# Two routed layers behind attention: row squares in transfers of 128 partitions, half tiles scored on both halves, first tables inside the branches

**Profiler page.** One profiled execution on the slowest core, in us unless ns is written; L12 is line 12 of the kernel. 1 busy time (PEld: TensorE's weight loads), 2 busy tenths in 40 slices (PEclk: granted clock), 3 DMA queues, 4 the chain that ended last, 5 costly groups with the idle time before them and its releaser, 6 DMA issues.

```text
span 1036.9 us, 25278 instructions
## 1 busy us (share of the span) xinstructions
PE 984.6 (95%) x6666; PEld 690.8 (67%) x6666; DVE 663.8 (64%) x2715; ACT 341.7 (33%) x1087; POOL 193.5 (19%) x406
## 2 busy tenths in 40 slices
PE   3999999998999999999999998999999999999993
PEld 2888888876756757674767675666757665676771
DVE  5788888866796877687767668545453445444332
ACT  3877777743132232222222222112221213112111
POOL 1122222321121122122121232201111101111011
PEclk9999999999999999999999999999999999999997
DMA  9976657764125515151515150365525245211100
GB/s 176 223 171 153 153 143 223 277 247 128 40 59 177 197 43 188 42 186 42 188 43 191 43 196 27 70 208 194 197 49 189 71 160 171 68 32 42 36 20 13
DMA packets 148576, 131.65 MB, mean 127 GB/s; under 512 B 96204, under 2 KB 121100, under 8 KB 146320
## 3 DMA queue, kind: packets, MB, share of 16 engines
q1 hardware_dynamic: 123136, 51.42, 21.6%
q10 hardware_dynamic: 17376, 57.75, 15.4%
q0 software_dynamic: 7984, 21.56, 6.0%
HBM read 102.52 MB, written 26.92 MB: 125 GB/s over the span
## 4 chain that ended last, share of the span: by engine, by line
PE 53%; issue 24%; DMA 11%; POOL 5%; DVE 4%; POOLq 1%; ACT 1%; SPq 1%; DVEq 0%; ACTq 0%
PE bank L1620 14%; PE bank L1630 13%; DMA bins<-q_in,sidx 10%; PE bank L1514 8%; PE bank L1566 5%; PE bank L1605 4%; PE bank L1742 4%; PE bank L1718 3%; POOL q_in L872 3%; POOL pad_p L815 2%; PE bank L1532 1%; DMA kv<-in_k_dram 1%; PE bank L1726 0%; POOL x_g L651 0%; DMA pay<-bins 0%
## 5 line engine op out<-in xcount | busy, mean ns | idle before, releaser
L1620 PEld LDWEIGHTS bank<-x_gt,w_sb 128*128 128x128 f32 x1856 | 211.8, 193 | 10.7 <-issue 8.1
L1620 PE MATMUL bank<-x_gt,w_sb 128*128 128x128 f32 x1856 | 215.8, 277 | 2.5 <-ACT x_gt L981 2.5
L1630 PE MATMUL bank<-w_sb,h_t 128*128 128x512 f32 x464 | 204.1, 593 | 1.5 <-ACT h_t L1043 1.5
L815 POOL TENSOR_TENSOR pad_p<-zeros 128x1 f32<-128x1 f32 x159 | 37.0, 233 | 767.2 <-DVE y_two L1415 229.9
L1630 PEld LDWEIGHTS bank<-w_sb,h_t 128*128 128x128 f32 x464 | 85.9, 190 | 98.8 <-issue 98.8
L1043 ACT ACTIVATE h_t<-bank 128x256 f32<-128x256 f32 x168 | 61.7, 383 | 248.0 <-PE bank L1620 233.7
L1279 DVE STREAM_TRANSPOSE x_st<-x_g 128x512 f32<-128x512 f32 x66 | 73.0, 1107 | 57.8 <-DMA pay<-bins 47.3
L1620 PEld LDWEIGHTS bank<-x_gt,kv 128*128 128x128 f32 x832 | 95.8, 195 | 6.9 <-issue 3.5
L1620 PE MATMUL bank<-x_gt,kv 128*128 128x128 f32 x832 | 97.5, 279 | 2.4 <-ACT x_gt L981 2.4
L1630 PE MATMUL bank<-kv,h_t 128*128 128x512 f32 x208 | 91.7, 593 | 0.0
L1080 ACT ACTIVATE y_two<-y_two 128x512 f32<-128x512 f32 x32 | 20.2, 631 | 192.9 <-DVE y_two L1415 153.0
(11 more groups left out here) (207 smaller groups left out, 1360.1 us busy)
## 6 DMA issues: line engine op xcount, KB each, us to landing
w_sb<-in_moe_w_dram ACTq DMA_DIRECT2D x18, 2048.0 KB, 9.1
kv<-in_moe_w_dram ACTq DMA_DIRECT2D x8, 2048.0 KB, 8.5
x_g<-bins SPq DMA_DIRECT2D x388, 32.0 KB
w_sb<-in_moe_w_dram SPq DMA_DIRECT2D x4, 2048.0 KB, 12.9
q_in<-in_q_dram SPq DMA_DIRECT2D x24, 256.0 KB, 3.8
kv<-in_k_dram SPq DMA_DIRECT2D x24, 256.0 KB, 4.4
kv<-in_v_dram SPq DMA_DIRECT2D x24, 256.0 KB, 3.5
kv<-in_moe_w_dram SPq DMA_DIRECT2D x2, 2048.0 KB, 13.0
```

The source lines that it names most:

```text
L815: return nc.gpsimd.tensor_tensor(pad_p[:, at:at + 1], zeros[:, 0:1], zeros[:, 0:1], ALU.add)
L1620: m_ = T.matmul(banks[k][:, f * P:(f + 1) * P], w1[:, c * FF + at:c * FF + at + P], x_gt[:, c, :], start=(c == 0), stop=(c == KC - 1))
L1630: m_ = T.matmul(banks[4][:, :], h_t[:, c, :], w2[:, c * DM:(c + 1) * DM], start=(c == 0), stop=(c == FC - 1))
```

**Timings so far.**

| what | value |
|---|---|
| median of 3 runs | 1038.77 us (1037.3 to 1039.06) |
| the profiled execution | 1038.48 us |
| its span | 1036.9 us |
| TensorE matmul busy | 984.6 us (95%) |
| TensorE weight load busy (overlaps) | 690.8 us (67%) |
| VectorE busy | 663.8 us (64%) |
| ScalarE busy | 341.7 us (33%) |
| GpSimd busy | 193.5 us (19%) |
| granted TensorE clock, mean | 0.992 |
| DMA, mean | 127 GB/s |

**Computes.**

```python
def _attn_ref(q, k, v, n_global, n_local):           # 8 global columns, window of 96
    scores = scale * np.matmul(q, k.transpose(0, 1, 3, 2))
    is_global = pos[None, :] < int(n_global)
    is_local = (rel >= 0) & (rel < int(n_local))
    dist = np.where(is_global & ~is_local, float(n_local), np.abs(rel))
    scores = np.where(is_global | is_local, scores - slopes * dist, -1e9)
    a = softmax(scores)
    return np.matmul(a, v)

def _moe_ref(x, w_gate, w_output_gate, w1, w2):       # first routed layer
    logits = x @ w_gate
    e_idx = np.argmax(logits, axis=1)
    gate_w = softmax(logits)[np.arange(N), e_idx]
    eom = 1.0 / (1.0 + np.exp(-(x @ w_output_gate)))
    for e in range(E):
        mask = e_idx == e
        ye = np.maximum(x[mask] @ w1[e], 0.0) @ w2[e]
        out[mask] = gate_w[mask, None] * eom[mask, e, None] * ye

def _moe2_ref(x, expert_emb, tau, w1, w2):            # second routed layer
    xn, en = x / (norm(x) + 1e-6), expert_emb / (norm(expert_emb) + 1e-6)
    logits = xn @ en.T / tau
    ...                                               # argmax, softmax weight, same two products
```

**Change tried.** Five edits come together. (1) A tile's rows are fetched in four transfers that write all 128 partitions (two for a half tile), where it were eight (four) that write 32; for this the split of the 512 columns changes, so each w1 is fetched in four transfers of rows of 4 KB, where it was one with 16 KB in one piece, and VectorE's transposition reads 32 neighbours where it read every fourth number. (2) In the first layer a half tile's output is put on both halves of the partitions, and each half is scored against four of the eight embeddings; ScalarE multiplies by the token's scale in its copy, and VectorE's addition of the two halves multiplies too. (3) The table of the first layer is made inside each branch of the attention, and VectorE reads the flag earlier. (4) The first k and q block are transposed (TensorE) and copied (ScalarE) before the branch, and not as its first instructions. (5) The general attention, which does not run with these inputs, gets the waits that go with this.

```diff
         def load_w(eng, at):
-            eng.dma_start(w1_bufs[at % BUFS], W1[at // E][at % E].rearrange("(p c) f -> p (c f)", c=KC))\
-                .then_inc(w1_ld[at % BUFS], 16)
+            for c in range(KC):
+                rows = W1[at // E][at % E].rearrange("(k c a) f -> c k a f", k=SQS, a=SQ)[c]
+                eng.dma_start(w1_bufs[at % BUFS][:, c * FF:(c + 1) * FF], rows).then_inc(w1_ld[at % BUFS], 16)
...
-        def square_rows(rows):
-            return rows.rearrange("(m b) f -> b m f", b=SQ)
+        def squares(rows):
+            return rows.rearrange("b (k f) -> k b f", k=SQS)
...
                 def load_x(at, low, high):
                     sp.wait_ge(L.t1, at)
-                    for k in range(SQS):
-                        cols = slice(k * P, (k + 1) * P)
-                        sp.dma_start(x_g[k * SQ:(k + 1) * SQ, 0:2, :], square_rows(low[:, cols])).then_inc(L.x_ld, 16)
-                        sp.dma_start(x_g[k * SQ:(k + 1) * SQ, 2:4, :], square_rows(high[:, cols])).then_inc(L.x_ld, 16)
+                    for m in range(SQS):
+                        rows = (low, high)[m // 2][m % 2 * SQ:(m % 2 + 1) * SQ, 0:DM]
+                        sp.dma_start(x_g[:, m, :], squares(rows)).then_inc(L.x_ld, 16)
                     load_pay(at, low, high)
                 def load_half(at, low):
                     sp.wait_ge(L.t1, at)
-                    for k in range(SQS):
-                        sp.dma_start(x_g[k * SQ:(k + 1) * SQ, 0:2, :], square_rows(low[:, k * P:(k + 1) * P]))\
-                            .then_inc(L.x_ld, 32)
+                    for m in range(SQS // 2):
+                        sp.dma_start(x_g[:, m, :], squares(low[m * SQ:(m + 1) * SQ, 0:DM])).then_inc(L.x_ld, 32)
                     load_pay(at, low, src[ZERO:ZERO + UNIT, :])
...
             act.wait_ge(s_flag, 1)
             fast = act.value_load(fast_i[0:1, 0:1], min_val=0, max_val=1)
+            copy_k(0, 0)
+            copy_q(0, 0)
             with act.If(fast > 0):
-                copy_k(0, 0)
-                copy_q(0, 0)
...
-                def high_sums(i):
+                def other_sums(i):
+                    act.wait_ge(L.sc, i + (1 + FIRST))
                     act.wait_ge(L.mm2, i + (1 + FIRST))
                     act.wait_ge(L.y, i + FIRST)
-                    nc.scalar.activation(tmp_b[0:UNIT, :], banks[4][UNIT:P, :], ACT.Copy).then_inc(L.yt, 1)
+                    if n == 0:
+                        nc.scalar.activation(tmp_b[UNIT:P, :], banks[4][0:UNIT, :], ACT.Copy, scale=scale[0:UNIT, :])
+                    nc.scalar.activation(tmp_b[0:UNIT, :], banks[4][UNIT:P, :], ACT.Copy,
+                                         scale=scale[UNIT:P, :]).then_inc(L.yt, 1)
...
             V.tensor_copy(fast_i[:, :], n_f[:, 6:7]).then_inc(s_flag, 1)
+            dve.wait_ge(s_flag, 1)
+            fast = dve.value_load(fast_i[0:1, 0:1], min_val=0, max_val=1)
...
             def squares_turned(rows):
                 return V.transpose(x_st[:, :, :].rearrange("p c (m b) -> p c m b", b=SQ),
-                                   rows[:, :, :].rearrange("p m (a c) -> p c m a", c=KC))
+                                   rows[:, :, :].rearrange("p m (c a) -> p c m a", a=SQ))
...
                 def y_half(i):
...
-                    chain(V.tensor_tensor(y_sb[0:UNIT, :], banks[4][0:UNIT, :], tmp_b[0:UNIT, :], ALU.add))
-                    V.tensor_scalar(y_sb[0:UNIT, :], y_sb[0:UNIT, :], scale[0:UNIT, :], None, ALU.mult).then_inc(L.y, 1)
+                    rows = P if n == 0 else UNIT
+                    V.scalar_tensor_tensor(out=y_sb[0:rows, :], in0=banks[4][0:rows, :], scalar=scale[0:rows, :],
+                                           in1=tmp_b[0:rows, :], op0=ALU.mult, op1=ALU.add).then_inc(L.y, 1)
...
-                    for e in range(E):
+                    for e in range(E // 2 if half else E):
                         t_ = V.tensor_tensor_reduce(dot_out[e], y_sb, emb[:, e * DM:(e + 1) * DM], 1.0, 0.0,
                                                     ALU.mult, ALU.add, dot[:, e:e + 1])
                     chain(t_)
                     dve.wait_ge(L.yc, i + (1 + FIRST))
                     neg = y_row[:, DM:DM + E]
-                    chain(V.tensor_tensor(neg, dot[:, :], emb_inv, ALU.mult))
+                    few = E // 2
+                    if half:
+                        issue(V.tensor_tensor(neg[0:UNIT, 0:few], dot[0:UNIT, 0:few], emb_inv[0:UNIT, 0:few], ALU.mult))
+                        chain(V.tensor_tensor(neg[0:UNIT, few:E], dot[UNIT:P, 0:few], emb_inv[UNIT:P, few:E], ALU.mult))
+                    else:
...
             with dve.If(fast > 0):
                 attention_steps(dve, step, early_work)
+                tables(0, layers[0], Chain(dve, s_tab_fast))
...
             slots0 = 0
             for n, L in enumerate(layers):
-                tables(n, L)
+                if n == 1:
+                    tables(n, L, link)
                 slots0 = experts(n, L, slots0)
...
             pe.wait_ge(s_flag, 1)
             fast = pe.value_load(fast_i[0:1, 0:1], min_val=0, max_val=1)
+            k_transposes(0, 0)
+            q_transposes(0, 0)
             with pe.If(fast < 1):
...
             with pe.Else():
-                k_transposes(0, 0)
-                q_transposes(0, 0)
                 attention_steps(pe, step, after_step)
```

More of the change, by code:

```diff
@@ L65, in attention_moe_moe @@
     SQS = P // SQ
-    X_DMAS = 16 * (2 * SQS + 2)
+    W1_DMAS = 16 * KC
+    X_DMAS = 16 * (SQS + 2)
     TILE_DMAS = 16 * (SQS + 1)
@@ L202, in attention_moe_moe @@
         s_iota = sem("s_iota")
+        s_tab_fast = sem("s_tab_fast")
+        s_tab_gen = sem("s_tab_gen")
         s_small = sem("s_small")
@@ L295, in general_loads @@
                 sp.wait_ge(vo_ld[j], 16)
+                if j == 0:
+                    sp.wait_ge(k_ps, 1 + FIRST)
+                    sp.wait_ge(q_ps, 1 + FIRST)
                 if j > 0:
@@ L358, in general_act @@
         def general_act(act):
+            act.wait_ge(k_done, since(1))
+            act.wait_ge(q_done, since(1))
             with act.Fori(0, B) as b:
@@ L649, in early_tiles @@
             for e, (rows, at) in enumerate(((x_g, first_pay), (x_g1, EARLY))):
-                for k in range(SQS):
-                    pool.dma_start(rows[k * SQ:(k + 1) * SQ, :, :],
-                                   square_rows(bins[n][e * CAP:e * CAP + P, k * P:(k + 1) * P])).then_inc(x_tile[n], 16)
+                for m in range(SQS):
+                    pool.dma_start(rows[:, m, :], squares(bins[n][e * CAP + m * SQ:e * CAP + (m + 1) * SQ, 0:DM]))\
+                        .then_inc(x_tile[n], 16)
                 pool.dma_start(pay[:, bass.ds(at, 1), :].rearrange("p o c -> p (o c)"),
@@ L984, in load_emb @@
             def load_emb():
-                act.dma_start(emb, expert_emb.rearrange("e d -> (e d)").partition_broadcast(P)).then_inc(s_emb_ld, 16)
+                half = E // 2
+                act.dma_start(emb[0:UNIT, :], expert_emb.rearrange("e d -> (e d)").partition_broadcast(UNIT))\
+                    .then_inc(s_emb_ld, 16)
+                for at, es in ((0, slice(half, E)), (half * DM, slice(0, half))):
+                    act.dma_start(emb[UNIT:P, at:at + half * DM],
+                                  expert_emb[es, :].rearrange("e d -> (e d)").partition_broadcast(UNIT))\
+                        .then_inc(s_emb_ld, 16)
             def first_copy():
@@ L1011, in emb_squares @@
             def emb_squares(es):
-                act.wait_ge(s_emb_ld, 16)
+                act.wait_ge(s_emb_ld, 48)
                 for e in es:
@@ L1122, in _ @@
                         next_copy(i + 1)
-                        high_sums(i)
+                        other_sums(i)
                         if n == 0:
@@ L1300, in x_turn, with tables @@
                 squares_turned(x_g).then_inc(L.t1, 1)
-            def tables(n, L):
+            def tables(n, L, link):
                 dve.wait_ge(L.counts, 1)
@@ L1348, in experts @@
                 dve.wait_ge(L.table, 1)
-                STEP_LINKS = 13 if n == 0 else 19
+                STEP_LINKS = 14 if n == 0 else 19
                 at, no = 0, 0
@@ L1363, in chain, with gate_weights @@
                     dve.wait_ge(L.link, STEP_LINKS * at + no)
-                def gate_weights(i, e, row):
+                def gate_weights(i, e, row, half):
                     if n == 1:
@@ L1395, in gate_weights @@
                                                      in1=g_tmp4[:, 1:2], op0=ALU.add, op1=ALU.mult))
-                    V.reciprocal(scale[:, :], g_tmp4[:, 2:3]).then_inc(L.sc, 1)
+                    if half:
+                        issue(V.reciprocal(scale[UNIT:P, :], g_tmp4[0:UNIT, 2:3]))
+                        V.reciprocal(scale[0:UNIT, :], g_tmp4[0:UNIT, 2:3]).then_inc(L.sc, 1)
+                    else:
```

(26 more changed lines are left out.)

**Predicted.** TensorE, busy for 95% of the span, was taken to bound the kernel. Terms of -5.5, -2.5, -1, +1 and -0.5 us summed to -8.5 us, 1030.3 us, raised to 1031.5 us; 8 in 10 between 1026 and 1037.5.

**After the run.** Run time went up by 18.5%.

The kernel became much slower: 1229.38 us median against 1038.63 us, a ratio of 1.1845 (95% interval 1.183 to 1.1861). The profiled execution has a span of 1226.3 us.

What follows compares the result with a forecast made beforehand.

Steps and rivals of the forecast that it cites:

- TensorE bounds the kernel, only its waits can be won: Whole kernel: TensorE is busy for 95% of the span and no matmul goes, so only its waits can be won.
- w1's four issues: ScalarE, first layer: four issues for one of 0.35 us delay each change of expert about 1 us, mostly covered; +1 us.
- My strongest way to be slower: Branch entered 3 us later, four issues hold up the ReLU 1 us at some 12 expert changes: 1046 us; slower 0.08.
- Fewer transfers per tile help: First tiles of each layer: with the tables inside the branch, shortens two waits for rows, 4.9 us in all; together -2.5 us.
- The table inside the branches: First tiles of each layer: with fewer transfers per tile, shortens two waits for rows, not to zero; together -2.5 us.
- k and q ahead: Start: k and q are transposed while TensorE would otherwise enter the branch; -1 us.
- My doubt: Start, first scores at 17.04 us: if entering the branch costs as much after the transposes as before, little is gained.
- Half tiles: First layer: VectorE saves some 2.7 us per half tile, so all TensorE waits for scores should vanish; -5.5 us.
- A shorter end of the last tile: End of the last tile: it gets shorter; -0.5 us.

**Why the prediction was wrong.**

I forecast 1031.5 us, 0.7% faster; measured were 1229.38 us, 18% slower. The main cause is the shape of the new transfers. Each of w1's four has a source whose slowest dimension has 4 entries, and it runs on a quarter of the 16 DMA engines: while w1 moved alone the DMA share was 0.26 at 100 GB/s, and mostly 4 of its packets were in flight, where the weights before had moved at a share of 0.94 and 322 GB/s. One w1 of 2 MB took 28 us, where it had taken about 7 us. ScalarE, which issues these transfers, stood in the issues for some 12 us at a change of expert, the next ReLU came late, and TensorE waited 101.0 us in 14 waits for it. At the start of the first layer SyncE stood in its issues in the same way, and TensorE waited another 16.4 us for weights and 19.3 us for a tile's rows. With w1 and the rows of x fetched in transfers over 32 partitions, and every other edit kept, the kernel took 1035.4 us. With 2 entries in place of 4 it took 1513.86 us (one run), at a share of 0.13, 50 GB/s and 2 packets in flight.

The Trainium skill has this rule, in DMA: Bandwidth & Descriptors, section "Why a DMA increments its semaphore by 16 and not by 1": a transfer gets the largest number of engines up to 16 that divides the slowest dimension (other than 1) of both its access patterns. By that rule w1's transfers get 4 engines, with two entries 2, and over 32 partitions 16; the trace agrees, with w1's packets mostly 4, 2 and 14 to 17 at a time and DMA shares of 0.26, 0.13 and 0.91. I read the diff as "four transfers of all 128 partitions", looked at the destination, and not at how the source was nested.

Point by point:

- **TensorE bounds the kernel, only its waits can be won.** Right for gains, and blind to losses: an engine that is busy 95% of the time can still be made to wait 150 us more. And the lower clock (0.924 where it was 0.992) came with 39.2 us more of busy time, a cost that the prediction has no term for.
- **w1's four issues: +1 us, since one took 0.35 us.** This is the step that failed. I priced issues by their count, at the old duration, and took the transfer behind them for as fast as before. The four took 6.38 us and the unchanged one behind them 5.49 us. Repairing w1 alone won 144.6 us. With both fetches repaired the four issues took 2.2 us. The timeline before was also misread: in it the ReLU starts after the issue, but it waited for TensorE and not for the issue. My strongest way to be slower, a ReLU held up at some 12 changes of expert, was the right place; I gave it 1 us each, and at the twelve where the wait was over 3 us it was 8.0 us on average.
- **Fewer transfers per tile help: part of -2.5 us.** Wrong. The new form of the rows of x alone in the old kernel made it 0.3% slower (1040.93 us), and putting the old form back in the changed kernel won 35.8 us.
- **The table inside the branches: the rest of -2.5 us.** Right in kind, and too small: alone it won 4.5 us (1033.34 us). The waits for a tile's rows went from 4.9 to 1.6 us.
- **k and q ahead: -1 us.** Right in kind, too small: 2.6 us alone (1035.22 us). My doubt was that entering the branch would cost as much behind the transposes as before them. It did not: the first scores began at 14.38 us where it was 17.04 us.
- **Half tiles: -5.5 us.** Wrong in sign: alone this edit cost 5.1 us (1042.92 us). I took the sum of all waits for scores for the loss of half tiles, and the work taken off VectorE for the gain. Taking work off VectorE did not bring that gain: the waits for scores grew from 5.8 to 7.8 us. What the rows show of why: a faster half tile starts the fetch of the weights sooner, 0.2 us behind the scatter of its rows where it was 0.7 to 1.0 us, and GpSimd is held by that scatter 8.2 to 8.7 us where it was 3.1 to 6.1 us; full tiles pay with two more small instructions; and the embeddings come in three transfers, for which TensorE waits 4.0 us. In the profiled executions the waits in all grew by only 0.5 us and the busy time by 2.6 us, with a lower clock behind the wait for the embeddings. How the 5.1 us divide among these stays open: moving ScalarE's use of the embeddings later changed nothing (1042.74 us), since the wait came back 8 us later, and a kernel in which the scatter keeps its lead was not tried.
- **A shorter end of the last tile: -0.5 us.** No run shows this by itself.

Without the new fetches the three other edits together made the kernel 0.2% slower (1039.66 us). The table and the early k and q without the half tiles made 1030.37 us, so beside them the half tile edit costs 9.3 us, more than the 5.1 us that it costs alone; why, no run shows. That 1030.37 us is near the forecast is luck: other edits made it than the ones that I counted on most.

**What to carry to other kernels.**

Before counting transfers, write down the outermost dimension of source and destination of each. Where the source had 4 or 2 entries there that could not be merged with the next, the transfer here ran on 4 or 2 DMA engines, although it filled 128 or 64 partitions. To permute rows on the way in, cut by partitions (32 at a time: 11.4 us for 2 MB here) and not by the inner block (28 us). And on an engine that both issues transfers and computes, a slow transfer is paid twice: by whoever needs the data, and by all that stands behind the issue.

**What was not expected of the hardware.**

- An issue is not of constant length. On ScalarE's queue a w1 transfer of 512 KB took 0.46 us to issue (median) over 32 partitions and up to 4.6 us with 4 entries outermost; on SyncE's, four in a row took 31.52 us. With two entries seven issues took 24.61 us. A transfer issued behind the four, itself unchanged, took 5.49 us to issue.
- One w1 of 2 MB took a median of 6.7 us in one transfer with rows of 16 KB and 11.4 us in four transfers over 32 partitions with rows of 4 KB, both on all DMA engines (shares in these windows 0.94 and 0.91). Whether the length of the rows or their order in DRAM makes the difference was not separated.
- More DMA engines at once, slower packets: a packet of 4 KB of w1 took 164 ns (median) with about 4 in flight and 314 ns with about 16.
- VectorE's transposition of 128 x 512 took 1107 ns when it read every fourth number, and 711 ns when it read 32 neighbours.
- A lead within 1 us goes with who waits in the DMA engines. A scatter issued about 1.0 us ahead of the weights held GpSimd for 3.1 and 3.4 us (2 cases), one issued 0.71 us ahead for 5.8 to 6.1 us (5 cases, same kernel), one issued 0.21 to 0.24 us ahead for 8.2 to 8.7 us (7 cases).
